# Where the scaling of x stands in the vector engine's order, and which engine copies the spread sums

## The edit

At the stage of group 3, `x_out_pair` for the pair before is issued ahead of `add_bias` for group n + 3, no longer behind it. The two copies of the spread sums to `den_rows` move from ScalarE to VectorE, at the head of `x_out_pair`; ScalarE has none of them any more, for the last pair neither.

```diff
@@ scalar
-            def den_copy(m):
-                act.wait_ge(den_spread, m + 1)
-                if m:
-                    act.wait_ge(x_out, m)
-                nc.scalar.activation(den_rows[:, 0:512], den_bank(m)[:, 0:512], ACT.Copy)
-                nc.scalar.activation(den_rows[:, 512:S], mixes[:, S:S + S - 512], ACT.Copy).then_inc(den_out, 1)
...
-                if g == 2 and m >= 1:
-                    den_copy(m - 1)
...
-            relu_period(0, after_kept=last_copy, after_second=logits_out)
+            relu_period(0, after_second=logits_out)
@@ vector
             def x_out_pair(m):
 
                 b, p = divmod(m, PAIRS)
+                dve.wait_ge(den_spread, m + 1)
+                nc.vector.tensor_copy(den_rows[:, 0:512], den_bank(m)[:, 0:512])
+                nc.vector.tensor_copy(den_rows[:, 512:S], mixes[:, S:S + S - 512]).then_inc(den_out, 1)
+                dve.wait_ge(den_out, m + 1)
                 dve.wait_ge(mixed, (m + 1) * NG)
-                dve.wait_ge(den_out, m + 1)
...
+                if g == 3 and m >= 1:
+                    x_out_pair(m - 1)
                 if n + 3 < ALL:
                     add_bias(n + 3)
-                if g == 3 and m >= 1:
-                    x_out_pair(m - 1)
```

More of the change, by code:

```diff
@@ L842, in logits_out, with relu_period @@
                                      ACT.Copy).then_inc(lg_out, 1)
-            def relu_period(p, turned=None, turning=None, after_kept=None, after_second=None):
+            def relu_period(p, turned=None, turning=None, after_second=None):
                 keep(p, 0)
@@ L851, in relu_period @@
                     x2_row(turned + 1, bank[7])
-                if after_kept is not None:
-                    after_kept()
                 relu(p, 0)
@@ L872, in relu_period @@
                         x2_row(turning + n, bank[0] if n != 1 else bank[4])
-            def last_copy():
-                den_copy(BLOCKS - 1)
-            relu_period(0, after_kept=last_copy, after_second=logits_out)
+            relu_period(0, after_second=logits_out)
             relu_period(1)
```

## The computation

```python
scores = q @ k.T / sqrt(64) + bias          # 4 batches x 8 heads x 576 x 576, masked to a window of 128
attn = exp(scores - max); attn /= attn.sum(-1) + 1e-9
x = (attn @ v) -> [2304, 512]
P = sinkhorn(x @ w_gate)                    # 8 iterations
out = sum over 8 experts of P[:, e] * (relu(x @ w1[e]) @ w2[e])
h = out @ w_in; result = (h * cos(h)) @ w_out
```

## Baseline

| what | us |
|---|---|
| median of 3 runs | 2047.22 (2046.78 to 2048.36) |
| profiled execution, its time | 2044.1 |
| its span | 2042.3 |
| TensorE busy | 2012.5 (99%) |
| VectorE busy | 978.0 (48%) |
| ScalarE busy | 701.5 (34%) |
| GpSimd busy | 678.0 (33%) |

### One profiled run, no edit

One profiled execution on the slowest core, in us unless ns is written; L12 is line 12 of the kernel. 1 busy time (PEld: TensorE's weight loads), 2 busy tenths in 40 slices (PEclk: granted clock), 3 DMA queues, 4 the chain that ended last, 5 costly groups with the idle time before them and its releaser, 6 DMA issues.

```text
span 2042.3 us, 33095 instructions
## 1 busy us (share of the span) xinstructions
PE 2012.5 (99%) x11030; PEld 1798.8 (88%) x11030; DVE 978.0 (48%) x2022; ACT 701.5 (34%) x1689; POOL 678.0 (33%) x642
## 2 busy tenths in 40 slices
PE   8889999999999999999999999999999999999999
PEld 6668888998998998999989989989989898998998
DVE  5553455554433433434434434344344357766666
ACT  7772221222222222212212212212222355655655
POOL 3364522241314222231314232222313597423210
PEclk9999999999999999999999999999999999999999
DMA  5477744645636545546446455446455578645543
GB/s 152 127 251 295 297 185 181 236 159 207 233 150 238 195 177 229 206 158 236 193 172 257 159 206 231 172 198 236 156 209 230 213 288 313 269 165 200 231 160 154
DMA packets 99147, 424.99 MB, mean 208 GB/s; under 512 B 28432, under 2 KB 28432, under 8 KB 93968
## 3 DMA queue, kind: packets, MB, share of 16 engines
q1 hardware_dynamic: 99088, 424.20, 54.1%
HBM read 386.42 MB, written 37.75 MB: 208 GB/s over the span
## 4 chain that ended last, share of the span: by engine, by line
PE 96%; DVE 2%; issue 1%; ACT 1%; DMA 0%; DVEq 0%; SPq 0%; ACTq 0%
PE bank L636 33%; PE bank L653 31%; PE mix_bank L653 16%; PE mix_bank L636 9%; PE bank L548 2%; PE mix_bank L586 2%; PE bank L569 2%; PE bank L599 1%; DVE h_lo L1190 1%; PE bank L670 0%; DVE h_turn L1176 0%; PE mix_bank L599 0%; DVE h_gate L1183 0%; PE bank L709 0%; DMA q_raw<-in_qT 0%
## 5 line engine op out<-in xcount | busy, mean ns | idle before, releaser
L636 PE MATMUL bank<-ring,w 128*128 128x384 f32 x3960 | 721.4, 335 | 3.2 <-ACT h_turn L822 2.2
L636 PEld LDWEIGHTS bank<-ring,w 128*128 128x128 f32 x3960 | 690.7, 188 | 10.1 <-ACT h_turn L822 3.5
L653 PE MATMUL bank<-w,h_hi 128*128 128x512 f32 x1920 | 592.9, 390 | 0.0
L822 ACT ACTIVATE h_turn<-bank 128x384 f32<-128x384 f32 x360 | 176.5, 490 | 1021.6 <-PE bank L636 1020.2
L653 PEld LDWEIGHTS bank<-w,h_hi 128*128 128x128 f32 x1920 | 359.5, 188 | 72.2
L653 PE MATMUL bank<-w,h_lo 128*128 128x512 f32 x960 | 375.0, 391 | 0.0
L653 PE MATMUL mix_bank<-w,h_hi 128*128 128x512 f32 x960 | 297.3, 391 | 2.3 <-DVE h_lo L1190 2.2
L430 POOL CAST w<-raw 128x512 fp32r<-128x512 f32 x80 | 51.8, 647 | 615.1 <-PE bank L636 615.1
L1096 DVE SCALAR_TENSOR_TENSOR h_lo<-bank,h_hi 128x384 fp32r<-128x384 f32 x288 | 159.4, 554 | 155.5 <-ACT h_hi L827 151.0
L636 PE MATMUL mix_bank<-ring,w 128*128 128x384 f32 x1080 | 216.8, 335 | 0.0
L653 PEld LDWEIGHTS mix_bank<-w,h_hi 128*128 128x128 f32 x960 | 179.2, 188 | 40.7 <-DVE h_lo L1190 4.4
(11 more groups left out here) (111 smaller groups left out, 1754.9 us busy)
## 6 DMA issues: line engine op xcount, KB each, us to landing
ring<-operands SPq DMA_DIRECT2D x420, 768.0 KB, 8.1
operands<-staged SPq DMA_DIRECT2D x42, 768.0 KB, 4.5
raw<-in_wA SPq DMA_DIRECT2D x20, 1024.0 KB, 10.4
raw<-in_wB SPq DMA_DIRECT2D x20, 1024.0 KB, 6.0
k_raw<-in_kT SPq DMA_DIRECT2D x16, 288.0 KB, 2.8
q_raw<-in_qT SPq DMA_DIRECT2D x16, 288.0 KB, 3.3
out<-y SPq DMA_DIRECT2D x18, 256.0 KB, 2.8
vv<-in_v SPq DMA_DIRECT2D x32, 128.0 KB, 2.9
```

What stands on the lines that cost most here:

```text
L636: last = nc.tensor.matmul(bank[4 * f + PRODUCT_BANK[i]][:, 0:TOK], w1[:, i, w, c, fs], ring[:, i, x, c, :], start=(c == 0 and s == 0 and i ...
L653: last = nc.tensor.matmul(bank[Y_BANK[SUB * j + n]][:, :], h[:, j, f, ns], w2[:, w, f, :], start=(f == order[0] and s == 0), stop=(f == or ...
L822: nc.scalar.activation(h_turn[:, j, f, :], bank[src][:, 0:TOK], ACT.Copy, scale=scale).then_inc(kept, 1)
```

## Expected

The prediction took TensorE to bound the kernel, in attention too. From 2047.2 us it took 15 us for the gaps ahead of the mixes and added back 3.5 us of losses, giving about 2035.5 us, range 2030.5 to 2043 us.

## Timing with the edit

Change in run time: -0.65%.

The kernel took 2034.07 us (median of 4 runs, 2033.0 to 2035.21), against 2047.36 us before on the same chip. The ratio is 0.9935, with a 95% interval of 0.9917 to 0.9952: faster by 0.65%, or 13.3 us. The traced execution took 2034.59 us with a span of 2032.8 us.

A forecast was written before the change was run, and what follows sets the result against it.

The forecast's parts named there:

- The gap ahead of the mix is all there is to win in attention, and about 1.0 us of every 1.08 goes: Attention, first mix of each pair: TensorE's one regular gap nearly goes, 15 us in all at most over 15 pairs.
- The end of x: Attention, one pair: VectorE copies from about 84.56 (0.68 and 0.2 us), x takes 0.82 us and ends near 86.3.
- What ScalarE sheds buys nothing: Attention, the copies taken off ScalarE: no gain, as ScalarE isn't on the path to the mix.
- VectorE's later work costs about 2 us, as the division can be held up by GpSimd: Attention, a pair's last mix: waits up to 1 us for VectorE in some half of the later pairs, 2 us lost.
- At the start of the experts an earlier start meets operands that haven't landed, 1 to 2 us: Start of the experts, DMA 96% busy: operands may not have landed for the earlier start, another 1 to 2 us lost.
- The two terms taken off: Losses set against the 15 us gain: 2 us for VectorE's later work in attention, 1 to 2 us for late expert operands.

## Review

### Why the prediction was right

The forecast was 2035.5 us, faster, within 2030.5 to 2043 us; measured were 2034.07 us. The main cause of the gain is the place of x in VectorE's order. Before, the next group's bias stood between the spread sums and x, and it had to wait for TensorE's transposes; TensorE then waited up to 1.08 us for x, once per pair, 15.0 us in all. With only the two statements exchanged, and the copies left on ScalarE, the kernel took 2034.4 us, as fast as with the full change, and the wait was 0.2 us in all.

- *The gap ahead of the mix is all there is to win in attention, and about 1.0 us of every 1.08 goes.* It held: 0.7 us of 15.0 us were left. The copies took 0.69 and 0.21 us, against 0.68 and an estimated 0.2 us. The end of x was forecast 86.3 - 84.56 = 1.74 us behind the start of the copies, and it was 87.04 - 85.37 = 1.67 us.
- *What ScalarE sheds buys nothing.* It held: with the copies on VectorE and early, but x behind the bias, the kernel took 2046.82 us against 2048.14 us, no difference within the interval. With the copies on VectorE and behind the bias it took 2060.9 us, so the moved copies are harmless only because they stand ahead of the bias.
- *VectorE's later work costs about 2 us, as the division can be held up by GpSimd.* This term was too large. The division's first step did take up to 1.79 us, yet only one mix waited behind it, 0.5 us for the copy that VectorE makes after that division. The two rows of that case:

```profile
96.87 1.81 POOL L470 TENSOR_TENSOR x_sum<-x,x_sum 128x768 f32<-128x768 f32 x1
96.93 1.79 DVE L972 TENSOR_SCALAR sums<-sums 128x10 f32<-128x10 f32 x1
```

  The same step takes 0.17 us where GpSimd is in no instruction: of the seven between 63 and 115 us five took 0.17 us, and two 1.19 and 1.79 us. Both ended just behind the GpSimd instruction that had started before them: here at 98.72 us against 98.68 us, and at 81.39 us against 81.36 us. So most were not held up at all, and VectorE's slack took up nearly all of the others. By the Trainium skill, "SBUF — State Buffer", section "Who interferes with whom", `tensor_scalar` can go into a mode that uses the ports shared with GpSimd, and then shuts GpSimd out or is shut out by it for a whole instruction; the trace agrees, 1.79 us beside GpSimd's 1.81 us.
- *At the start of the experts an earlier start meets operands that haven't landed, 1 to 2 us.* The place was right and the term, in the trace, too small by its clock part: a wait of 1.83 us, and behind it 12 matmuls that took 3.90 us instead of 2.37 us, at a granted clock of 0.68 over that stretch. 14.4 us were won by the fifteenth pair's spread sums, and 10.95 us were left behind the first products. The cause of the wait: the queue's 1 MB load of the next weights was issued 0.76 us ahead of the operand loads. Before the change it was issued 147.62 - 143.72 = 3.90 us ahead of them, of which the queue spent 3.4 us waiting for TensorE's last scores. TensorE came 14.4 us earlier, but the weights' load, which stands behind GpSimd's stores, only 143.72 - 132.18 = 11.5 us. With that load moved behind the operands the wait and the slow matmuls went in both traces taken of it; the medians moved by 1.0 and 1.5 us only, within overlapping intervals, so what the collision costs in ordinary runs is less sure than the 3.4 us (1.83 + 1.53) of the trace. With the order alone changed, the first products waited 2.8 us as well, so the moved copies have no part in it. By the Trainium skill, "DMA: Bandwidth & Descriptors", section "Queues, rings and completion order", each DMA engine consumes the descriptors of one ring in order; the trace is in keeping with it, as the first product waited 1.83 us for operands asked for at 132.94 us behind the load, and not at all without the load ahead of them. Whether the order in the ring or the shared time of the DMA engines held the operands, no run here separates.

The two terms taken off, 2 and 1.5 us, were in part wrong in opposite ways: the first measured 0.5 us, the second 3.4 us in the trace (1.83 + 1.53). Together they are near the 3.5 us forecast, which is luck, and the sum is better than its parts. As written, 2047.2 - 15 + 3.5 is 2035.7 us and not 2035.5; nothing hangs on it.

In the traces the parts add up. 10.95 us were left behind the first products, and about 1.4 us went in longer waits for VectorE between 1650 and 1750 us, where nothing was changed (96.23 us of TensorE busy in that stretch, against 97.65 us before): that gives the 9.5 us between the spans. The medians show 13.3 us of gain, as the traced execution of before was 3.3 us below its median; where it was quicker isn't known. The longer waits are no accident of one trace. Late in the run TensorE waited for VectorE (its tile `h_lo`) 3.7 and 3.5 us in the two traces of the full change, and 2.2 us both before it and with the order alone. What makes them was not tried.

### What to carry to other kernels

Where the bottleneck engine waits for a result, look at what its maker has in its program ahead of it. Here an instruction with slack of its own, which itself waited for the bottleneck engine, stood in front of the one with none; exchanging two statements was worth 13 us, and moving work between engines nothing. When one engine is made earlier by a lot, look for loads that its waits used to keep apart: here a load of weights that had been issued 3.90 us ahead of the operands came only 0.76 us ahead of them.

### What was not expected of the hardware

With the copies moved to VectorE and x left behind the bias, the clock fell in attention too, beside waits that were only a little longer. Waits of 1.08 us per pair left the granted clock at 1.00 from 20 to 100 us. With waits of 1.5 us per pair it was 0.96 from 20 to 60 us and from 60 to 100 us, and transposes behind such a wait took 1.08 us instead of 0.63 us. But it was 1.00 from 100 to 140 us with the same waits, and of the fourteen pairs with a wait of 1.5 us between 20 and 160 us only two, at 22 and 95 us, had slow matmuls behind it. So the length of the wait alone doesn't settle it; what else does was not tried. TensorE's busy time over the whole run grew from 2012.5 to 2020.3 us in this trace with the same instructions, and not all of it in attention: the stretch from 1740 to 1760 us had a granted clock of 0.91.
